# Chunks of 512 instead of 384 tokens in three matrix products of a fused attention, mixing and gating kernel

**Profiler page.** One profiled execution on the slowest core, in us unless ns is written; L12 is line 12 of the kernel. 1 busy time (PEld: TensorE's weight loads), 2 busy tenths in 40 slices (PEclk: granted clock), 3 DMA queues, 4 the chain that ended last, 5 costly groups with the idle time before them and its releaser, 6 DMA issues.

```text
span 397.4 us, 7240 instructions
## 1 busy us (share of the span) xinstructions
PE 379.2 (95%) x2654; PEld 354.7 (89%) x2654; DVE 188.9 (48%) x469; ACT 138.6 (35%) x280; POOL 205.0 (52%) x170
## 2 busy tenths in 40 slices
PE   7688898988899999999999999999999999999996
PEld 4577787876699999999999999999888999999996
DVE  3658987799954411222113555310237646234222
ACT  1577888487980110311011123322236501111000
POOL 4778762398987760645334767751008287332000
PEclk9899999999999999999999999999999999999999
DMA  8979944334102310011000133241000010001222
GB/s 277 331 217 294 272 125 107 87 87 115 40 2 79 108 26 0 2 53 54 0 0 2 53 82 85 59 119 53 2 0 0 2 36 19 0 0 40 90 89 99
DMA packets 13882, 30.83 MB, mean 78 GB/s; under 512 B 1696, under 2 KB 5024, under 8 KB 13856
## 3 DMA queue, kind: packets, MB, share of 16 engines
q1 hardware_dynamic: 13856, 30.48, 25.5%
HBM read 27.33 MB, written 3.15 MB: 77 GB/s over the span
## 4 chain that ended last, share of the span: by engine, by line
PE 84%; DVE 7%; POOL 4%; DMA 2%; issue 2%; SPq 1%; ACT 0%; DVEq 0%; POOLq 0%
PE ps L890 75%; PE ps L907 4%; PE ps L942 2%; DMA vt<-v_t 2%; PE ps L923 2%; POOL vs L456 1%; POOL vtree L436 1%; DVE turns L786 1%; DVE wrh L659 1%; DVE xth L731 1%; DVE xtl L733 1%; DVE zr L799 1%; SPq L329 1%; DVE ang L790 1%; PE ps L981 1%
## 5 line engine op out<-in xcount | busy, mean ns | idle before, releaser
L810 DVE TENSOR_TENSOR resid<-resid,ps 128x384 f32<-128x384 f32 x32 | 17.7, 552 | 60.5 <-PE ps L890 60.5
L524 POOL TENSOR_TENSOR vnl<-vraw,vnh x12 | 16.9, 1440 | 36.7 <-ACT vnh L646 36.7
L544 ACT ACTIVATE probs<-probs,negmax 128x120 f32<-128x120 f32 x96 | 29.8, 389 | 10.0 <-DVE negmax L699 10.0
L890 PE MATMUL ps<-wsh,vnl 128*128 128x384 f32 (+1 forms) x96 | 32.1, 335 | 0.0
L890 PE MATMUL ps<-wrh,zl 128*128 128x384 f32 (+1 forms) x96 | 32.1, 335 | 0.0
L890 PE MATMUL ps<-wrh,zh 128*128 128x384 f32 (+1 forms) x96 | 32.1, 335 | 0.0
L890 PE MATMUL ps<-wsh,vnh 128*128 128x384 f32 (+1 forms) x96 | 32.1, 335 | 0.0
L890 PE MATMUL ps<-wil,zh 128*128 x96 | 32.1, 335 | 0.0
L890 PE MATMUL ps<-wsl,vnh 128*128 128x384 f32 (+1 forms) x96 | 32.1, 334 | 0.0
L890 PE MATMUL ps<-wrl,zh 128*128 128x384 f32 (+1 forms) x96 | 32.1, 334 | 0.0
L890 PE MATMUL ps<-wih,zh 128*128 x96 | 32.1, 334 | 0.0
(11 more groups left out here) (118 smaller groups left out, 1064.2 us busy)
## 6 DMA issues: line engine op xcount, KB each, us to landing
vs<-v_win SPq DMA_DIRECT2D x8, 585.0 KB, 6.2
kt<-k_t SPq DMA_DIRECT2D x8, 400.0 KB, 5.3
qs<-q_t SPq DMA_DIRECT2D x8, 384.0 KB, 5.4
vt<-v_t SPq DMA_DIRECT2D x8, 384.0 KB, 6.7
out<-resid SPq DMA_DIRECT2D x16, 192.0 KB, 1.9
raw<-w_tokr SPq DMA_DIRECT2D x8, 288.0 KB, 2.8
raw<-w_toki SPq DMA_DIRECT2D x6, 384.0 KB, 3.0
raw<-w_sg SPq DMA_DIRECT2D x8, 288.0 KB, 2.8
```

The costliest lines, as they stand in the source:

```text
L524: pool.tensor_tensor(rows(vnl[b], j, DM), rows(vraw[b], j, DM), rows(vnh[b], j, DM).bitcast(F32), ALU.subtract).then_inc(vnl_done, 1)
L544: last = act.activation(p, p, ACT.Exp, bias=negmax[s][:, j:j + 1], scale=-1.0)
L810: dve.tensor_tensor(resid_tile(k, c), resid_tile(k, c), ps[:, 4 + k, 0:CH], ALU.add).then_inc(mix_used, 1)
L890: last = pe.matmul(dst, a, b, start=n == 0, stop=n == len(every) - 1)
```

**Starting point.**

| what | value |
|---|---|
| device time, median of 3 runs (range) | 400.47 us (400.45 to 401.61) |
| profiled execution: its own time / its span | 399.14 us / 397.4 us |
| granted TensorE clock, mean of the span | 0.996 |
| TensorE matmul busy | 379.2 us (95%) |
| weight load busy, overlaps matmuls | 354.7 us (89%) |
| VectorE / ScalarE / GpSimd busy | 188.9 / 138.6 / 205.0 us |
| chain that ended last, TensorE's share | 84% |
| one store of the output: 192 KB, median from issue to landing | 1.9 us |
| one load of `w_tokr`: 288 KB, the same | 2.8 us |

**Task.**

```python
# token and channel mixing
theta = x @ w_theta
y = einsum('ts,bsd->btd', w_tok_r, x * cos(theta)) + einsum('ts,bsd->btd', w_tok_i, x * sin(theta))
u = x + y
x2 = u + maximum(u @ w_ch, 0)              # channel mixing
# gated unit
h = gelu_tanh(x2 @ w_in)                   # w_in: 512 x 1024
gate, v = h[..., :512], h[..., 512:]       # gate projection, value projection
v_n = (v - mean(v)) / sqrt(var(v) + 1e-6) * g_ln
v_s = einsum('ts,bsd->btd', w_sg, v_n) + b_sg[None, :, None]
out = x2 + (gate * v_s) @ w_out            # output projection
```

**Change tried.** The three products go by three chunks of 512 tokens instead of four of 384, with their loops unrolled. The tiles of split operands, and the gate, now lie like the residual (for each channel tile all tokens in order). The spatial mixing stays in halves of 384, so output chunks wait for two, three and four of them, and channel mixing's chunks for 24, 28 and 32 of the token mixing's additions. The casts of `w_in` on VectorE stand after single residual additions (`IN_AT`) instead of in pairs ahead of each chunk, and the low parts of the first two are made before the last `ul`. The output array has another layout, undone on the host. The diff, cut to its core:

```diff
+WIDE = 512
+NWIDE = T // WIDE
+MIXED = (24, 28, 32)
+GATED = (2, 3, 4)
+IN_AT = (0, 1, 3, 4, 6, 7)
...
+        def wide_tile(t, k, c):
+            return t[:, ds(c * WIDE + k * T, WIDE)]
+        def wide_chunk(t, c):
+            return by_k(t[:, :])[:, :, ds(c * WIDE, WIDE)]
+        def half_chunk(t, c):
+            return by_k(t[:, :])[:, :, ds(c * CH, CH)]
...
@@ SyncE: stores @@
-            with sp.Fori(0, NCH) as c:
+            for c in range(NWIDE):
                 for k in range(KD):
                     sp.wait_ge(o_added, c * KD + (k + 1))
                     sp.dma_start(out[ds(c * KD + k, 1), :, :].rearrange("a p t -> (a p) t"),
-                                 resid_tile(k, c)).then_inc(stored, 16)
+                                 wide_tile(resid, k, c)).then_inc(stored, 16)
...
@@ GpSimd: low parts @@
-            with pool.Fori(0, NCH) as c:
+            for c in range(NWIDE):
                 pool.wait_ge(uh_done, c + 1)
-                pool.tensor_tensor(by_k(chunk(ul, c)), resid_chunk(c), by_k(chunk(uh, c).bitcast(F32)),
+                pool.tensor_tensor(wide_chunk(ul, c), wide_chunk(resid, c), wide_chunk(uh, c).bitcast(F32),
                                    ALU.subtract).then_inc(ul_done, 1)
-            for c in range(NCH):
-                for j in range(2):
-                    n = 2 * c + j
-                    lo("in_u" if n < KD else "in_v", n % KD, J_IN + n, j)
+                if c == 1:
+                    for n in range(2):
+                        lo("in_u", n, J_IN + n, n)
+            for c in range(NWIDE):
+                for n in range(2 * c + 2, 2 * c + 4):
+                    lo("in_u" if n < KD else "in_v", n % KD, J_IN + n, n % 2)
                 pool.wait_ge(x2h_done, c + 1)
...
@@ ScalarE: high parts and gate @@
-            with act.Fori(0, NCH) as c:
-                act.wait_ge(mix_used, c * KD + (16 + KD))
-                act.activation(by_k(chunk(uh, c)), resid_chunk(c), ACT.Copy).then_inc(uh_done, 1)
+            for c in range(NWIDE):
+                act.wait_ge(mix_used, MIXED[c])
+                act.activation(wide_chunk(uh, c), wide_chunk(resid, c), ACT.Copy).then_inc(uh_done, 1)
...
-                    act.activation(gate[:, ds(c * (KD * CH) + k * CH, CH)], ps[:, 4 + k, 0:CH],
+                    act.activation(wide_tile(gate, k, c), ps[:, 4 + k, 0:WIDE],
                                    ACT.Gelu_apprx_tanh).then_inc(gate_used, 1)
...
@@ VectorE: channel mixing @@
-            for c in range(NCH):
-                for j in range(2):
-                    n = 2 * c + j
-                    hi("in_u" if n < KD else "in_v", n % KD, J_IN + n, j, (J_IN + n) // 2)
+            for n in range(2):
+                hi("in_u", n, J_IN + n, n, (J_IN + n) // 2)
+            for c in range(NWIDE):
                 for k in range(KD):
                     dve.wait_ge(chan_done, c * KD + k + 1)
-                    dve.scalar_tensor_tensor(out=resid_tile(k, c), in0=ps[:, k, 0:CH], scalar=0.0,
-                                             in1=resid_tile(k, c), op0=ALU.max, op1=ALU.add
+                    dve.scalar_tensor_tensor(out=wide_tile(resid, k, c), in0=ps[:, k, 0:WIDE], scalar=0.0,
+                                             in1=wide_tile(resid, k, c), op0=ALU.max, op1=ALU.add
                                              ).then_inc(chan_used, 1)
+                    if c * KD + k in IN_AT:
+                        n = 2 + IN_AT.index(c * KD + k)
+                        hi("in_u" if n < KD else "in_v", n % KD, J_IN + n, n % 2, (J_IN + n) // 2)
...
@@ TensorE @@
-            def over_chunks(stage):
-                stage(0)
-                with pe.Fori(1, NCH) as c:
-                    stage(c)
-            def chunk_product(wh, wl, xh, xl, first_bank, ready, used, done):
-                def stage(c):
-                    pe.wait_ge(ready, c + 1)
+            def wide_product(wh, wl, xh, xl, first_bank, ready, ready_at, used, done):
+                for c in range(NWIDE):
+                    pe.wait_ge(ready, ready_at[c])
                     for k in range(KD):
-                        if not isinstance(c, int):
+                        if c:
                             pe.wait_ge(used, c * KD + (k - 3))
-                        products(ps[:, first_bank + k, 0:CH],
+                        products(ps[:, first_bank + k, 0:WIDE],
...
-            over_chunks(chunk_product(wch, wcl, uh, ul, 0, ul_done, chan_used, chan_done))
+            wide_product(wch, wcl, uh, ul, 0, ul_done, (1, 2, 3), chan_used, chan_done)
...
-            over_chunks(chunk_product(wuh, wul, x2h, x2l, 4, x2l_done, gate_used, gate_done))
+            wide_product(wuh, wul, x2h, x2l, 4, x2l_done, (1, 2, 3), gate_used, gate_done)
...
-            over_chunks(chunk_product(woh, wol, gh, gl, 0, gl_done, o_added, o_done))
+            wide_product(woh, wol, gh, gl, 0, gl_done, GATED, o_added, o_done)
```

More of the change, by code:

```diff
@@ L236, in by_k @@
             return t.rearrange("p (k t) -> p k t", k=KD)
-        def chunk(t, c):
-            return t[:, ds(c * (KD * CH), KD * CH)]
         def resid_tile(k, c):
             return resid[:, ds(c * CH + k * T, CH)]
-        def resid_chunk(c):
-            return by_k(resid[:, :])[:, :, ds(c * CH, CH)]
+        def wide_tile(t, k, c):
[4 more added lines that the diff above has]
+            return by_k(t[:, :])[:, :, ds(c * CH, CH)]
         def scores(h, g):
@@ L407, in _ @@
                     sp.dma_start(out[ds(c * KD + k, 1), :, :].rearrange("a p t -> (a p) t"),
-                                 resid_tile(k, c)).then_inc(stored, 16)
-            sp.wait_ge(stored, 16 * NCH * KD)
+                                 wide_tile(resid, k, c)).then_inc(stored, 16)
+            sp.wait_ge(stored, 16 * NWIDE * KD)
         @block.gpsimd
@@ L506, in _ @@
                 lo("ch", n, J_CH + n, n % 2)
-            with pool.Fori(0, NCH) as c:
+            for c in range(NWIDE):
                 pool.wait_ge(uh_done, c + 1)
-                pool.tensor_tensor(by_k(chunk(ul, c)), resid_chunk(c), by_k(chunk(uh, c).bitcast(F32)),
+                pool.tensor_tensor(wide_chunk(ul, c), wide_chunk(resid, c), wide_chunk(uh, c).bitcast(F32),
                                    ALU.subtract).then_inc(ul_done, 1)
-            for c in range(NCH):
-                for j in range(2):
-                    n = 2 * c + j
-                    lo("in_u" if n < KD else "in_v", n % KD, J_IN + n, j)
+                if c == 1:
[4 more added lines that the diff above has]
+                    lo("in_u" if n < KD else "in_v", n % KD, J_IN + n, n % 2)
                 pool.wait_ge(x2h_done, c + 1)
-                pool.tensor_tensor(by_k(chunk(x2l, c)), resid_chunk(c),
-                                   by_k(chunk(x2h, c).bitcast(F32)), ALU.subtract).then_inc(x2l_done, 1)
+                pool.tensor_tensor(wide_chunk(x2l, c), wide_chunk(resid, c), wide_chunk(x2h, c).bitcast(F32),
+                                   ALU.subtract).then_inc(x2l_done, 1)
             with pool.Fori(0, NCH) as c:
@@ L530, in _ @@
                 pool.wait_ge(gh_done, c + 1)
-                pool.tensor_tensor(chunk(gl, c), gated[c % 2][:, :], chunk(gh, c).bitcast(F32),
+                pool.tensor_tensor(half_chunk(gl, c), by_k(gated[c % 2][:, :]), half_chunk(gh, c).bitcast(F32),
                                    ALU.subtract).then_inc(gl_done, 1)
@@ L619, in _ @@
                                    ).then_inc(zih_done, 1)
-            with act.Fori(0, NCH) as c:
-                act.wait_ge(mix_used, c * KD + (16 + KD))
-                act.activation(by_k(chunk(uh, c)), resid_chunk(c), ACT.Copy).then_inc(uh_done, 1)
-            with act.Fori(0, NCH) as c:
+            for c in range(NWIDE):
+                act.wait_ge(mix_used, MIXED[c])
+                act.activation(wide_chunk(uh, c), wide_chunk(resid, c), ACT.Copy).then_inc(uh_done, 1)
+            for c in range(NWIDE):
                 act.wait_ge(chan_used, c * KD + KD)
-                act.activation(by_k(chunk(x2h, c)), resid_chunk(c), ACT.Copy).then_inc(x2h_done, 1)
+                act.activation(wide_chunk(x2h, c), wide_chunk(resid, c), ACT.Copy).then_inc(x2h_done, 1)
             act.preload_act_table(ACT.Gelu_apprx_tanh)
-            with act.Fori(0, NCH) as c:
+            for c in range(NWIDE):
                 for k in range(KD):
                     act.wait_ge(gate_done, c * KD + (k + 1))
-                    act.activation(gate[:, ds(c * (KD * CH) + k * CH, CH)], ps[:, 4 + k, 0:CH],
+                    act.activation(wide_tile(gate, k, c), ps[:, 4 + k, 0:WIDE],
                                    ACT.Gelu_apprx_tanh).then_inc(gate_used, 1)
@@ L649, in _ @@
                 act.wait_ge(gated_done, c + 1)
-                act.activation(chunk(gh, c), gated[c % 2][:, :], ACT.Copy).then_inc(gh_done, 1)
+                act.activation(half_chunk(gh, c), by_k(gated[c % 2][:, :]), ACT.Copy).then_inc(gh_done, 1)
         @block.vector
```

(44 more changed lines are left out.)

**After the run.** The edit saved 0.52% of the run time.

| what | before | after |
|---|---|---|
| device time, median of 20 runs each (range) | 400.98 us (399.24 to 403.69) | 398.96 us (397.22 to 403.45) |
| ratio after / before, 95% interval | | 0.9948 (0.9929 to 0.9966) |
| profiled execution: its own time / its span | 399.14 / 397.4 us | 398.88 / 397.0 us |
| TensorE instructions, busy | 2654, 379.2 us | 2510, 377.9 us |
| one store of the output, issue to landing | 192 KB, 1.9 us | 256 KB, 2.0 us |

The medians are of all 20 runs, while the ratio leaves out one slow run after the change (403.45 us). The change is faster by 0.52% (0.34% to 0.71%), 2.1 us of 400.98 (1.4 to 2.8 us). The two profiled spans differ by only 0.4 us, so spans alone would mislead: they must be split by stage.

What follows compares the result with a forecast made beforehand. TensorE was taken to bound the kernel where the change acts. Fewer matmuls gain 1.8 us and the tail gives back 0.35 us, which leaves 1.4 us and a forecast of 399.1 us, range 398.4 to 400.4.

Steps and rivals of the forecast that it cites:

- TensorE bounds the changed part: From 179.84 us the chain of waits is one 214.38 us piece on TensorE; only the last addition and store follow.
- Each matmul costs a fixed time: Three changed products on TensorE: 576 matmuls of 0.1733 us become 432 of 0.2270 us, a gain of 1.8 us.
- The tail gives 0.35 us back: Behind TensorE's end: last addition grows by a third of at most 0.55 us, last store carries 64 KB more.
- gaps of the loops: Unrolled loops: the prediction said that they showed no gap.
- The forecast of 399.1 us: Whole kernel: 399.1 us, range 398.4 to 400.4; chance 0.57 of over 0.3% faster, 0.34 within 0.3%, 0.09 slower.
- Every operand is ready 8 us or more ahead: GpSimd's subtractions (3.5 to about 4.7 us) and ScalarE's longer copies stay beside the path; each chunk gives TensorE about 10.9 us.
- The way to a loss: VectorE's input casts between residual additions: three late in a row hold banks, time near 404 us; chance of slower 0.09.

**Why the prediction was right.**

The main cause of the gain is that each matmul in the changed stages costs 13.3 ns beside its columns, the same at the three widths that were run, and the change needs 144 fewer of them for the same columns. With the chunks put back to 384 tokens and all else of the change left in, the five stages from channel mixing to the output projection took 182.64 us, as before the change (182.65 us), against 180.76 us with it; with the same columns in matmuls of 256 they took 186.44 us.

- *TensorE bounds the changed part, so only a shorter train of matmuls, a gap or the tail can move the time.* Right: TensorE was busy for 180.74 of the 180.76 us, and moving the weight casts on VectorE back ahead of the chunks changed none of it.
- *Each matmul costs a fixed time: 576 x 0.1733 us become 432 x 0.2270 us, 1.8 us less.* Right: the three changed stages lost 0.60, 0.64 and 0.60 us, the five together 1.89 us. Three widths lie on one line: 120.0 ns at 256 columns, 173.3 ns at 384, 226.7 ns at 512 (32.64 us / 144). That is 0.417 ns for a column, one period of 2.4 GHz, and 13.3 ns (32 periods) for the matmul. (The 0.1733 and 0.2270 us known beforehand give 12.2 ns by themselves; 13.3 ns comes out of 0.1733 us with a slope of one period.) The Trainium skill (TensorE: Matmul & The Clock Gate, section Back-to-back issue gap) gives N / 2.4 + 2.5 ns for an isolated warm matmul, which this stream of matmuls, each with a weight load, is not; the slope agrees, the constant does not, and the measured one decides. An estimate by that page's constant would have been 144 x 2.5 ns = 0.4 us of gain.
- *The tail gives 0.35 us back, from a longer last addition and a larger last store.* About right for these two, wrong for the tail: behind TensorE's end came 3.14 us (3.15 and 3.14 us in the other two runs with chunks of 512), before the change 3.13 us. With the chunks put back to 384 tokens alone it was 2.86 us, so the width cost 0.28 us; the addition grew by 0.13 us (0.56 to 0.69 us), and what follows the issue of the store by 0.15 us. But the change also took 0.27 us out of the tail at the same width: the wait for the last addition went from 0.13 to 0.03 us and that for the store's issue from 0.19 to 0.02 us, which fits the unrolled loops. The forecast had looked for gaps of the loops and found none; these two, on VectorE and SyncE, it left out. This is why 1.4 us was forecast and the trace shows 1.9 us; the runs say 2.1 us (1.4 to 2.8 us), in which both lie.
- *The forecast of 399.1 us.* That it lies 0.1 us from the measured 398.96 us is partly luck: the kernel before took 400.98 us in the 20 runs, not the 400.47 us that the forecast started from, and the gain was 2.1 and not 1.4 us.
- *Every operand is ready 8 us or more ahead.* Right: the low part of the last chunk of channel mixing was ready at 221.63 us and needed at 213.12 + 2 x 10.89 = 234.9 us (10.89 us is a chunk of 48 matmuls), the first of the gate projection at 231.57 us and needed at 245.80 us. The least was 13.1 us, for the second of the gate projection (243.58 and 256.7 us).
- *The way to a loss: casts of up to 1.7 us, each behind a load, hold the banks; three in a row for 13.5 us against 8.2 us.* The condition did not come about, but its size was read wrongly: 1.7 us was the mean of four casts, of which single ones took up to 2.94 us before the change, and 3.23 and 4.09 us after it. Even so the addition with the least to spare ended at 222.51 us, 4.2 us before its bank was wanted (213.12 + 5 x 2.72 = 226.7 us). With three casts in a row put ahead of a chunk, they and their loads kept VectorE from 227.26 to 235.18 us, 7.9 us, and TensorE still had no gap; the margin was 1.4 us.

Open is what the 13.3 ns consist of: no run here separates the matmul's own share from that of its weight load. Matmuls narrower than 256 columns were not run, so the line is not shown for them.

**What to carry to other kernels.**

Where TensorE runs without a gap, count its instructions: measure the distance from start to start at two widths that the kernel already has, and the line through them estimates another width (here 256 columns came out as expected from 384 and 512). Widen a matmul to the whole bank if the operands can be laid out for it, and leave the engines that have slack alone. To judge a change of half a per cent from two traces, compare the stretch that it touches from its first to its last matmul, and the tail behind it, not the spans.

**What the runs showed that was not expected.**

The five profiles, each of another kernel, differ by up to 4 us ahead of the part that was changed, though their programs are the same there. The token mixing took 99.86 to 99.87 us up to channel mixing in all of them, but it began at 111.71 (before), 113.25 (after), 111.84 (chunks of 384), 115.86 (matmuls of 256) and 115.67 us (casts ahead). The difference is there by the last addition that takes in a load of `v_t` (GpSimd, `vtree<-vt`): in the same order it starts at 50.14, 51.63, 50.31, 54.24 and 54.05 us, and from there to the token mixing it is 61.5 to 61.6 us in all five. The load of `v_t` that starts at 4.5 us in the chain of waits took 7.77, 8.13, 8.24, 11.24 and 11.17 us: the two longest go with the two latest starts. For the 1.5 us between the first two, the chain of the kernel after has a second such load right ahead of that addition, which the chain before does not have:

```profile
42.47 9.09 DMA vt<-v_t
```

That these loads are the cause was not tested, nor that they make the scatter between executions of one kernel.

A cast on VectorE that meets a subtraction on GpSimd waits it out. In the kernel after, VectorE (first fence) and GpSimd (second):

```profile
218.68 3.23 DVE L671 CAST wuh<-raw 128x512 fp32r<-128x512 f32 x1 [1.92 <-DMA raw<-w_in]
...
226.10 0.43 DVE L671 CAST wvh<-raw 128x512 fp32r<-128x512 f32 x1 [1.17 <-DMA raw<-w_in]
...
227.76 4.09 DVE L671 CAST wvh<-raw 128x512 fp32r<-128x512 f32 x1
```

```profile
217.03 4.60 POOL L519 TENSOR_TENSOR ul<-resid,uh 128x2048 fp32r<-128x2048 f32 x1
...
226.96 4.61 POOL L528 TENSOR_TENSOR x2l<-resid,x2h 128x2048 fp32r<-128x2048 f32 x1 [2.01 <-ACT x2h L637]
```

The casts at 218.68 and 227.76 us end about 0.3 us after the subtraction that was running (221.63 and 231.57 us), the free one takes 0.43 us. This agrees with the Trainium skill (SBUF — State Buffer, section SBUF: two separate sides), which says that GpSimd and some kinds of VectorE operation share a pair of ports that the first holds for its whole instruction. The residual addition that ran from 226.96 us beside the second subtraction took its usual 0.69 us. Longer subtractions on GpSimd, which this change makes, so leave room for longer such waits: before the change, with subtractions of 3.50 us, the longest cast of `w_in` took 2.94 us.
